# Seven block products placed ahead of a projection at the seam of two MLP layers

**Profile.** The page is one execution under the profiler, slowest core; times in us unless marked ns, Lnnn a source line. Parts: engine busy times, 40 slices in busy tenths (PEclk is TensorE's granted clock), DMA queues, the critical chain, the costliest instruction groups (busy, mean ns, idle before and its releaser), DMA issues.

```text
span 487.4 us, 7630 instructions
## 1 busy us (share of the span) xinstructions
PE 474.0 (97%) x2706; PEld 381.4 (78%) x2706; DVE 302.0 (62%) x738; ACT 258.2 (53%) x564; POOL 111.0 (23%) x142
## 2 busy tenths in 40 slices
PE   7999998999999999999999999999988999999997
PEld 4666776788888888888888888888877888888875
DVE  6788885446754453344335665698388776758471
ACT  4899995544334443443345555554365565564441
POOL 4776775029950000000000000073202200000000
PEclk9999999999999999999999999999999999999999
DMA  6666775360000000000000000000000101010011
GB/s 201 220 210 209 244 254 177 112 236 0 0 0 0 1 0 1 0 0 0 0 1 0 0 0 1 0 0 1 1 0 1 39 6 43 1 43 23 22 45 43
DMA packets 12527, 26.03 MB, mean 53 GB/s; under 512 B 3408, under 2 KB 5712, under 8 KB 12368
## 3 DMA queue, kind: packets, MB, share of 16 engines
q1 hardware_dynamic: 12496, 25.64, 15.2%
HBM read 22.48 MB, written 3.15 MB: 53 GB/s over the span
## 4 chain that ended last, share of the span: by engine, by line
PE 87%; DVE 7%; ACT 3%; DMA 1%; issue 1%; POOL 1%; SPq 0%; DVEq 0%
PE ps L1273 27%; PE ps L1288 26%; PE ps L1338 14%; PE ps L1312 9%; PE ps L1201 3%; PE ps L1156 3%; DVE probs L822 2%; PE ps L1321 2%; PE ps L1165 2%; PE ps L1211 1%; ACT probs L563 1%; DMA k_sb<-in_k_t 1%; POOL probs L476 1%; DVE neg_h L1047 1%; DVE x_lo L847 1%
## 5 line engine op out<-in xcount | busy, mean ns | idle before, releaser
L619 ACT ACTIVATE ps<-ps 128x512 f32<-128x512 f32 x48 | 27.9, 582 | 133.8 <-PE ps L1273 133.8
L935 DVE CAST act_hi<-act_sq 128x512 fp32r<-128x512 f32 x48 | 23.5, 490 | 114.7 <-ACT act_sq L624 111.6
L1273 PE MATMUL ps<-x_hi,w_in_hi 128*128 128x512 f32 x192 | 75.2, 392 | 0.0
L1273 PE MATMUL ps<-x_hi,w_in_lo 128*128 128x512 f32 x192 | 74.8, 389 | 0.0
L1273 PE MATMUL ps<-x_lo,w_in_hi 128*128 128x512 f32 x192 | 74.7, 389 | 0.0
L1288 PE MATMUL ps<-act_hi,w_out_hi 128*128 128x512 f32 x192 | 74.7, 389 | 0.0
L1288 PE MATMUL ps<-act_hi,w_out_lo 128*128 128x512 f32 x192 | 74.7, 389 | 0.0
L1288 PE MATMUL ps<-act_lo,w_out_hi 128*128 128x512 f32 x192 | 74.7, 389 | 0.0
L545 POOL TENSOR_TENSOR y_sums<-y_raw 128x256 f32<-128x256 f32 x6 | 5.1, 856 | 226.2 <-DVE w_out_lo L940 177.2
L476 POOL TENSOR_TENSOR probs<-probs,row_inv 128x512 f32<-128x512 f32 (+1 forms) x48 | 45.7, 973 | 21.7 <-DVE row_inv L835 21.7
L563 ACT ACTIVATE probs<-probs,neg_max 128x272 f32<-128x272 f32 (+2 forms) x96 | 46.7, 490 | 6.5 <-DVE neg_max L822 6.3
(11 more groups left out here) (134 smaller groups left out, 883.5 us busy)
## 6 DMA issues: line engine op xcount, KB each, us to landing
w_in_raw<-in_w_in SPq DMA_DIRECT2D x12, 512.0 KB, 3.8
w_out_raw<-in_w_out SPq DMA_DIRECT2D x8, 512.0 KB, 4.6
v_sb<-in_v SPq DMA_DIRECT2D x16, 192.0 KB, 3.4
out<-out_sb SPq DMA_DIRECT2D x12, 256.0 KB, 2.0
k_sb<-in_k_t SPq DMA_DIRECT2D x7, 408.0 KB, 6.3
q_sb<-in_q_t SPq DMA_DIRECT2D x7, 384.0 KB, 5.1
w_out_raw<-in_w_out SPq DMA_DIRECT2D x1, 2048.0 KB, 12.1
v_sinks<-in_v SPq DMA_DIRECT2D x64, 4.0 KB, 2.0
```

What stands on the lines that cost most here:

```text
L619: nc.scalar.activation(ps[:, H_BANK + u, :], ps[:, H_BANK + u, :], ACT.Relu).then_inc(relu_done, 1)
L935: dve.tensor_copy(act_hi[:, u, :], act_sq[:, u, :]).then_inc(act_hi_done, 1)
L1273: last = mm(ps[:, H_BANK + u, :], w[:, u, c, :], x[:, c, t * TILE1:(t + 1) * TILE1], start=(c == 0 and m == 0), stop=(c == DC - 1 and m == 2))
```

**Timings so far.**

| | before |
|---|---|
| median of three runs | 490.59 us |
| the profiled execution's own time | 489.26 us |
| its span | 487.4 us |
| TensorE matmuls, busy | 474.0 us (97%) |
| VectorE, busy | 302.0 us (62%) |
| ScalarE, busy | 258.2 us (53%) |
| granted TensorE clock | 1.0 of full speed |

**Reference program.**

```python
def _moe_ref(x, w_in, w_out):                      # first MLP, d_ff 2048
    h = np.maximum(x @ w_in, 0.0)
    return (h * h @ w_out)

def _moe2_ref(x, w_in, w_out, g_ln):               # second MLP, d_ff 1024
    h = x @ w_in
    e = np.exp(h - np.max(h, axis=-1, keepdims=True))
    solu = h * (e / (np.sum(e, axis=-1, keepdims=True) + 1e-09))
    mu, var = ...                                  # mean and variance of solu over d_ff
    return ((solu - mu) / np.sqrt(var + 1e-06) * g_ln) @ w_out

def reference(...):
    attn_out = _attn_ref(...)                      # 2 x 8 heads, 768 positions, head size 64,
    ...                                            # 4 sink keys and a window of 128
    x = attn_out as 1536 tokens x 512
    return _moe2_ref(_moe_ref(x, ...), ...)
```

**Patch.** On the last tile, TensorE does the seven products of pair 0 straight behind the last chunk's `hidden` and the fifteenth projection after them, where the fifteenth projection came first. A wait is added for the square of chunk 14, which is the last reader of the PSUM bank that the second product overwrites. The other tiles, and the programs of the other engines, stay as they were.

```diff
                 hidden(t, FC1 - 1, 1)
-                project(t, FC1 - 2, 0, False, False)
                 if t < TILES1 - 1:
+                    project(t, FC1 - 2, 0, False, False)
                     hidden(t + 1, 0, 0)
                 else:
                     pe.wait_ge(w2_in_ready, NPROD)
+                    pe.wait_ge(sq_done, FC1 * TILES1 - 1)
                     for n in range(NPROD):
                         product(0, n)
+                    project(t, FC1 - 2, 0, False, False)
                 project(t, FC1 - 1, 1, False, True)
             pe.wait_ge(y_out_act, 2 * (TILES1 - 1))
```

**Forecast.** Bound by TensorE until pair 0's products end, then by the VectorE and ScalarE chain to the first normed tile. A projection of 2.72 us less 0.5 gives a gain of 2.2 us: forecast 488.3 us, from 487.2 to 489.8 us.

**Effect.** The kernel needs nearly the same time, 0.47% less.

With the seven products ahead of the fifteenth projection the kernel takes 487.46 us, the median of 14 runs (486.88 to 488.82). The kernel before gave 489.4 us (14 runs, 488.94 to 491.43; the first three of them are the runs from which the forecast started, and the other eleven alone have a median of 489.27 us). The ratio is 0.9953, with a 95% interval from 0.994 to 0.9966: faster. The two medians lie 1.9 us apart, a quotient of 0.9960; 0.9953 is the quotient of the two means and would be 2.3 us.

A forecast was written before the change was run, and what follows sets the result against it.

The forecast's parts named there:

- What bounds the stretch from the last hidden chunk to the first contraction: TensorE until pair 0's products end, then for some 13 us the VectorE and ScalarE chain making the first normed tile.
- The ceiling of 3.1 us: At the first contraction: TensorE's own queue of products, projection and transposes, 22.66 us from 344.47, allows at most 3.1 us earlier.
- The piece that doesn't move with the chain: Pair 1's second snapshot and the 1.28 us table load behind it move only about 1.2 us; 0.5 us subtracted from 2.72.
- That the gain reaches the end: Behind the first contraction TensorE runs without waits, so all of the 2.2 us should reach the kernel's end.
- The danger that chunk 15's work delays the first snapshots: Last chunk's VectorE and ScalarE work overlaps first products; gain lost, 491.5 us; 0.06 for slower by over 0.5%.
- The level from which the gain was subtracted: Whole kernel's time before the change, taken as 490.59 us; less the 2.2 us gain it gave 488.3 us.
- The chances: For the whole kernel's time: 0.43 faster by over 0.5%, 0.51 within 0.5%, 0.06 slower by over 0.5%.
- the bound of 2.45 us: Gain in whole kernel time at the 0.5% limit for counting as faster; the forecast 2.2 us lies just below.

**Why the prediction of the change was right in its mechanism and wrong in its level.**

The main cause of the outcome: the products of pair 0 end one projection (2.72 us) earlier, and with them starts the VectorE and ScalarE chain to the first normed tile, on which TensorE had waited 1.3 us before the first transposes and 1.4 us before the first contraction. With the change these waits are none and 1.0 us. The stretch from the last hidden chunk to the first contraction fell from 28.64 to 26.61 us. The median time fell by 1.9 us, a ratio of 0.9953 (0.994 to 0.9966), and what follows the stretch took 117.2 us in both kernels.

**What bounds the stretch from the last hidden chunk to the first contraction: right.** The forecast said that the chain leaves TensorE inside the products and returns at the first contraction, so an earlier start of the products is worth what that chain gains, and that another order of the same matmuls costs TensorE nothing. With the projection put back behind the fourth product the stretch was 28.64 us and both waits were back. Behind the sixth product it was 26.60 us, as with the change.

**The ceiling of 3.1 us: right.** The forecast said that the stretch can shrink by no more, because TensorE's own queue then fills it. With VectorE's 2.07 us of splits of pair 2's tokens moved behind the split of the first transposed tile, TensorE no longer waited, and the stretch was 25.41 us, 3.23 us below that before.

**The piece that doesn't move with the chain: right in kind, a little small.** The forecast took 0.5 us off the 2.72 us, because the square root's table load stands behind the second snapshot of pair 1, and that snapshot follows a TensorE product that comes no earlier. The 0.5 us came from two readings: the load comes only about 1.2 us earlier, and VectorE leaves it about 1 us of slack. The traces have 1.10 us (the load starts 19.60 us behind the last hidden chunk before, 18.50 us now) and some 0.95 us, together 2.05 us. So the piece cost 0.69 us (2.72 - 2.03). With the root and its table load moved ahead of those snapshots the stretch fell by 0.68 us, to 25.93 us, 2.71 us below that before and so the whole projection. With that snapshot's copy done twice more, 1.26 us, it grew by 1.25 us. So the gain was 2.03 us where 2.2 had been forecast.

**That the gain reaches the end: right.** TensorE waited nowhere behind the contraction, in either kernel, and from the contraction to the end both took 117.2 us.

**The danger that chunk 15's work delays the first snapshots: it did so by little, and it cost nothing.** The first snapshot started at 343.81 us, right behind ScalarE's work for the last chunk, 0.27 us later against the products than before; VectorE's first sum came 4.28 us behind the first product's first matmul in both kernels. Two more copies of that snapshot left the stretch at 26.60 us.

**The level from which the gain was subtracted: this step failed.** The forecast took its 2.2 us off 490.59 us, the median of three runs that lay at 489.29, 490.59 and 491.43 us, and came to 488.3 us. The kernel before has a median of 489.4 us over 14 runs, so this term was 1.2 us too high. It outweighs the gain, which was 0.3 us too large against the 1.9 us measured, and the forecast lay 0.8 us above the measured 487.46 us. Held against 489.4 us, 488.3 us says 1.1 us faster, half of what the sum meant. The profiled execution, whose rows carried the sum, took 489.26 us; from that the same 2.2 us give 487.1 us. That the measured time lies inside the range, 487.2 to 489.8 us, is owed to the width of the range and not to the middle of it.

Why two of the three runs lay so high stays open. In one group of runs the executions of the kernel before with a granted clock of 0.999 or more on average had a median of 489.11 us and those below it 490.78 us, and traces with the lower mean show TensorE at about half its clock for some 4 us of the attention stage, ahead of all that the change touches. But in another group the lower clock went with the least time (488.93 us), the changed kernel's own 14 runs aren't separated by it (487.5 us at 0.999 or more, 487.35 us below), and the clocks of the three runs are not on record.

**The chances: the weights hid a gain that was there to be read.** The forecast gave 0.51 to a time within 0.5% of the kernel before and 0.43 to faster by more. The measured gain is 0.47%, so the outcome with the larger weight came true, but by little. Read as "no change", which the bound of 2.45 us invites, it is wrong: the interval, 0.994 to 0.9966, lies clear of 1. A gain that is read from waits inside one trace, 2.2 us with an uncertainty of a few tenths, is there even where it is smaller than such a bound.

The Trainium skill ("TensorE: Matmul & The Clock Gate", HAM oscillation — how this bites in real kernels) describes a TensorE that idles, is throttled to half its clock and starts again cold. The traces agree in part: the clock fell behind stretches with much idling (0.41 us busy of 2), yet not behind each of them (0.59 us busy of 2, at 1.00). What decides it, no run here shows.

**What to carry to other kernels.**

When independent work can be placed before or behind the source of a long chain on other engines, place it behind: TensorE's queue is as long either way, and the chain starts earlier, by the length of that work. Then follow the chain forward and look for the piece that hangs on the engine's own queue and not on the moved source, such as a table load behind a snapshot; the gain stops there until that piece is moved too. Subtract the gain from the time of the execution whose rows gave it, not from a median of a few scattered runs; here that would have given 487.1 us for a measured 487.46 us, in place of 488.3 us.

**What the runs showed of the hardware that was not expected.**

Executions of one kernel on one core differ by up to 3 us (488.67 to 491.89 us in one group of 29 runs). In four of the eleven traces the granted clock fell once, for about 4 us within the first 30 us, at 8 (twice), at 22 or at 26 us, and was 1.00 almost everywhere else. That stretch cost next to nothing to about 1 us by the start of the seam, less than the spread. A stretch measured inside a trace, from one instruction to another, was free of all that: it repeated to 0.01 us (26.60 or 26.61 us in the four kernels that leave its bound alone), while its start lay anywhere from 341.40 to 342.83 us.
